# Attention with score units that mix two heads, and value products of 64 keys spread over four array tiles

### What does this kernel compute?

```python
scores = scale * np.matmul(q, k.transpose(0, 1, 3, 2))
bias = slopes[:, None, None] * (-np.abs(rel).astype(np.float32))[None, :, :]
mask = (rel >= 0) & (rel < window)
scores = np.where(mask, scores + bias[None], -1000000000.0)
scores = scores - np.max(scores, axis=-1, keepdims=True)
attn = np.exp(scores)
attn = attn / (np.sum(attn, axis=-1, keepdims=True) + 1e-09)
out = np.matmul(attn, v)
...
h = np.maximum(x @ w_in, 0.0)
x = h * h @ w_out          # first layer
h = x @ w_in
out = h * np.cos(h) @ w_out  # second layer
```

### What was edited?

- Score units. Each of the two units of a query block now holds one half of its queries from each head (`unit_of(i, h ^ half)`). Unit j=0 has head 0's lower half and head 1's upper half, as the unit of the last 64 queries does. So this unit uses the same bias table, and the table `bias_tail` is gone; the tables are built with a slope per partition.
- The last unit's scores move from the bank of the value products to a score bank, and are computed with those of block 3 (`edge_scores`). The unit order is `[8, 7, 0, 1, 3, 5, 2, 4, 6]`.
- Value products over 64 keys are issued in groups of four, one for each 64x64 quarter of the array (two key halves by two heads) instead of two.
- A pair's four fills of transposes follow each other and use four PSUM banks (two of its own, two score banks), and are followed by the value products of the pair before.
- ScalarE copies both its fills within the same step; the roundings of `T1` and `T4` move into the steps of the attention; the last copy to x moves from VectorE to ScalarE.

```diff
-ORDER = [7, 8, 1, 3, 0, 5, 2, 4, 6]
-GROUP_OF = [3, 2, 2, 2, 2, 2, 2, 1, 1]
-EARLY_UNITS = [3, 6, 9, 9]
+ORDER = [8, 7, 0, 1, 3, 5, 2, 4, 6]
+GROUP_OF = [2, 3, 3, 3, 3, 3, 3, 2, 1]
+EARLY_UNITS = [4, 6, 9, 9]
+EDGE_UNITS = 3
...
-FIRST_HI = {11: "B11", 12: "T3", 13: "B21", 14: "T2", 15: "B22"}
+FIRST_HI = {7: "B11", 10: "B21", 11: "B22", 12: "T3", 13: "T1", 14: "T2", 15: "T4"}
...
-        S_BANK, PT_BANK, O_BANK = 0, 4, 6
+        S_BANK, O_BANK = 0, 6
+        PT_BANKS = [4, 5, 2, 3]
...
-                return psum[:, O_BANK + 1, TAIL_COL:TAIL_COL + BAND]
+                return psum[:, S_BANK + 2, TAIL_COL:TAIL_COL + BAND]
...
-                    last = pe.matmul(score_of(unit_of(i, h))[HALF * half:HALF * half + HALF], q_raw[d, r, q0:q0 + HALF],
+                    last = pe.matmul(score_of(unit_of(i, h ^ half))[HALF * half:HALF * half + HALF], q_raw[d, r, q0:q0 + HALF],
...
-            def first_scores(p):
+            def edge_scores(p):
...
-                    pe.wait_ge(biased, UNITS * (p - 1) + 2)
+                    pe.wait_ge(biased, UNITS * (p - 1) + EDGE_UNITS)
+                if p >= 3:
+                    pe.wait_ge(pt_act, 2 * (p - 2))
+                    pe.wait_ge(pt_dve, 2 * (p - 2) - 1)
                 scores(p, 3).then_inc(scores_ready, 1)
+                tail_scores(p).then_inc(scores_ready, 1)
...
-                if p >= 4:
-                    pe.wait_ge(x_ready, p - 3)
-                tail_scores(p).then_inc(scores_ready, 1)
...
+                if fill == 2:
+                    pe.wait_ge(biased, UNITS * min(p + 2, PAIRS - 1) + EDGE_UNITS)
...
-                pe.wait_ge(biased, UNITS * min(p + 3, PAIRS - 1) + 5)
...
                 for i in range(1, 4):
-                    for odd in range(2):
-                        n = 2 * i + odd
-                        product(0, n, keys_at(0, HALF * n, lower), REST_AT[i] + HALF * odd, final=n == 7)
-                        block = v_first[upper, r, :] if n == 2 else keys_at(1, HALF * (n - 3), upper)
-                        product(1, n, block, REST_AT[i] + HALF * odd, final=n == 7)
+                    even, odd = 2 * i, 2 * i + 1
+                    product(0, even, keys_at(0, HALF * even, lower), REST_AT[i])
+                    product(1, even, v_first[upper, r, :] if i == 1 else keys_at(1, HALF * (even - 3), upper), REST_AT[i])
+                    product(1, odd, keys_at(1, HALF * odd, lower), REST_AT[i] + HALF, final=i == 3)
+                    product(0, odd, keys_at(0, HALF * (odd - 3), upper), REST_AT[i] + HALF, final=i == 3)
...
             for s in range(PAIRS):
-                first_scores(s)
+                edge_scores(s)
+                other_scores(s)
                 if s == 2:
                     pe.wait_ge(pool_consts, 2)
-                    transposes(0, 0)
-                other_scores(s)
-                if s > 2:
-                    transposes(s - 2, 0)
                 if s >= 2:
-                    transposes(s - 2, 1)
+                    all_transposes(s - 2)
                 if s >= 3:
                     values(s - 3)
-                if s >= 2:
-                    transposes(s - 2, 2)
-                    transposes(s - 2, 3)
...
             values(PAIRS - 2)
-            transposes(PAIRS - 1, 0)
-            transposes(PAIRS - 1, 1)
+            all_transposes(PAIRS - 1)
             hidden_product(0, 3)
-            transposes(PAIRS - 1, 2)
-            transposes(PAIRS - 1, 3)
             hidden_product(0, 4)
...
# VectorE, loop over the steps
-                if s >= 3:
-                    copy_pt(s - 3, 3)
                 for n, u in enumerate(ORDER):
-                    if s >= 1 and n == (2 if s == 1 else 5):
+                    if s >= 1 and n == (3 if s == 1 else 6):
                         invert_sums(s - 1)
...
+                    if s >= 4 and n == 6 or s == 2 and n == 8:
+                        copy_pt(s - 2, 3)
                     bias_scores(s, n, u)
```

More of the change, by code:

```diff
@@ L44 @@
 TAIL_AT = [512, 640]
-TAIL_COL = 4 * HALF
+TAIL_COL = BAND
 MAIN_AT = [[384, 1024], [768, 1152], [896, 1280], [0, 128]]
@@ L55 @@
 FIRST_T = 11
-FIRST_HI = {11: "B11", 12: "T3", 13: "B21", 14: "T2", 15: "B22"}
+FIRST_HI = {7: "B11", 10: "B21", 11: "B22", 12: "T3", 13: "T1", 14: "T2", 15: "T4"}
+FIRST_HI_ORDER = list(FIRST_HI.values())
 FIRST_LO = {12: ("T3", 0), 13: ("B11", 0), 14: ("B11", 1), 15: ("T3", 1)}
@@ L60 @@
 FIRST_PAIRS = [8, 12, 16]
+FIRST_B_PAIRS = {"B11": 2, "B21": 4, "B22": 8}
 N = 768
@@ L177, in attention_mlp_kernel @@
         bias_first = place("bias_first", [P, H, P], F32, rest_at)
-        bias_tail = place("bias_tail", [P, H // 2, BAND], F32, rest_at)
         probs2 = place("probs2", [P, UNITS, BAND], F32, rest_at)
@@ L265, in attention_mlp_kernel, with unit_of @@
         block = ctx.enter_context(nc.Block())
-        def unit_of(i, h):
-            return 1 + 2 * i + h
+        def unit_of(i, j):
+            return 1 + 2 * i + j
         def score_of(u):
             if u == TAIL:
-                return psum[:, O_BANK + 1, TAIL_COL:TAIL_COL + BAND]
-            i, h = divmod(u - 1, 2)
+                return psum[:, S_BANK + 2, TAIL_COL:TAIL_COL + BAND]
+            i, j = divmod(u - 1, 2)
             if i == 3:
-                return psum[:, S_BANK + 2 + h, 0:BAND]
-            return psum[:, S_BANK + h, SCORE_COL[i]:SCORE_COL[i] + KEYS[i]]
+                return psum[:, S_BANK + 2 + j, 0:BAND]
+            return psum[:, S_BANK + j, SCORE_COL[i]:SCORE_COL[i] + KEYS[i]]
         def probs_of(p, u):
@@ L306, in moving_lo, with hi_done @@
             return x_quarter(x_lo, t, name) if name in PLACE else xt_lo[t % 2][:, MOVING_LO[name]]
+        def hi_done(t, name):
+            return len(MOVING) * t + (HI_ORDER if t else FIRST_HI_ORDER).index(name) + 1
         def lo_done(t, name):
@@ L499, in bias_tables @@
             def bias_tables(d):
[L500 to L505, removed]
+                for j in (2 * d, 2 * d + 1):
+                    pool.tensor_scalar(bias[:, j, :], distance[:, 0:BAND], slopes[:, j:j + 1], 1.0, ALU.mult, ALU.mult)
+                    last = pool.tensor_scalar(bias_first[:, j, :], distance[:, BAND:BAND + P], slopes[:, j:j + 1], 1.0,
+                                              ALU.mult, ALU.mult)
+                last.then_inc(bias_pool, 1)
             def normalise(p):
@@ L515, in first_moving_lo @@
                 pool.wait_ge(t_done, T_READ[name])
-                pool.wait_ge(xt_hi_ready, HI_ORDER.index(name) + 1)
+                pool.wait_ge(xt_hi_ready, hi_done(0, name))
                 pool.tensor_tensor(moving_lo(0, name)[:, k, :], moving_raw(0, name)[:, k, :],
@@ L521, in _ @@
             pool.wait_ge(upper_ready, 1)
-            pool.wait_ge(slopes_ready, 1)
+            pool.wait_ge(slopes_ready, 3)
             for d in range(1, H // 2):
@@ L575, in other_scores @@
                 scores(p, 2).then_inc(scores_ready, 1)
-                if p >= 4:
-                    pe.wait_ge(x_ready, p - 3)
-                tail_scores(p).then_inc(scores_ready, 1)
             def transposes(p, fill):
                 a = probs[p % PROBS_RING]
-                o = psum[:, PT_BANK + fill % 2]
+                o = psum[:, PT_BANKS[fill]]
                 pe.wait_ge(probs_ready, UNITS * p + EARLY_UNITS[fill])
[L585 to L589, removed]
+                if fill == 2:
+                    pe.wait_ge(biased, UNITS * min(p + 2, PAIRS - 1) + EDGE_UNITS)
+                elif fill == 0 and p > 0:
+                    pe.wait_ge(pt_act, 2 * p)
+                elif fill == 1 and p > 0:
+                    pe.wait_ge(pt_dve, 2 * p)
                 def turn(at, of):
@@ L593, in turn, with turn_main @@
                     return pe.transpose(o[:, at:at + P], of, ident[:])
-                def turn_main(i, h):
-                    lo = HALF if h == 1 and i > 0 else 0
-                    return turn(MAIN_AT[i][h], a[:, unit_of(i, h), lo:lo + P])
+                def turn_main(i, j):
+                    lo = HALF if j == 1 and i > 0 else 0
+                    return turn(MAIN_AT[i][j], a[:, unit_of(i, j), lo:lo + P])
                 def turn_rest(i):
@@ L620, in transposes, with all_transposes @@
                 last.then_inc(transposed, 1)
+            def all_transposes(p):
+                for fill in range(4):
+                    transposes(p, fill)
             def values(p):
@@ L630, in values @@
                     pe.wait_ge(x_ready, p)
-                pe.wait_ge(biased, UNITS * min(p + 3, PAIRS - 1) + 5)
                 def product(h, n, block, at, first=False, final=False):
+                    rows = slice(block.base_partition(), block.base_partition() + block.shape[0])
                     return pe.matmul(psum[D * h:D * h + D, O_BANK + n % 2, HALF * (n // 2):HALF * (n // 2) + HALF],
-                                     block, m[block.base_partition():block.base_partition() + block.shape[0], at:at + HALF],
```

(108 more changed lines are left out.)

### What did one profiled run look like?

The page is one execution under the profiler, slowest core; times in us unless marked ns, Lnnn a source line. Parts: engine busy times, 40 slices in busy tenths (PEclk is TensorE's granted clock), DMA queues, the critical chain, the costliest instruction groups (busy, mean ns, idle before and its releaser), DMA issues.

```text
span 851.8 us, 16172 instructions
## 1 busy us (share of the span) xinstructions
PE 843.3 (99%) x5846; PEld 766.7 (90%) x5846; DVE 648.1 (76%) x1456; ACT 522.7 (61%) x1145; POOL 79.4 (9%) x174
## 2 busy tenths in 40 slices
PE   7999999999999999999999999999999999999998
PEld 5888999999999999999999998999899889899996
DVE  7999979787687676696776787767887777767665
ACT  7999444342353343343433787777787777787775
POOL 7779500000000000000000000000000000000000
PEclk9999999999999999999999999999999999999999
DMA  7775716647588788679768556556575655675522
GB/s 244 235 245 187 274 68 254 209 161 258 204 294 306 247 283 313 243 259 322 266 239 303 192 192 195 180 188 197 171 257 191 190 191 174 206 244 176 192 74 75
DMA packets 72190, 185.34 MB, mean 218 GB/s; under 512 B 7216, under 2 KB 19760, under 8 KB 70064
## 3 DMA queue, kind: packets, MB, share of 16 engines
q1 hardware_dynamic: 71248, 183.23, 63.9%
q10 hardware_dynamic: 864, 1.08, 0.4%
HBM read 141.82 MB, written 42.47 MB: 216 GB/s over the span
## 4 chain that ended last, share of the span: by engine, by line
PE 97%; DVE 2%; ACT 0%; issue 0%; POOL 0%; DVEq 0%
PE psum L697 41%; PE psum L731 23%; PE psum L736 15%; PE psum L738 8%; PE psum L635 4%; PE psum L593 3%; PE psum L538 2%; PE psum L547 0%; ACT probs L827 0%; PE psum L555 0%; DVE hidden_sum L1241 0%; DVE work L1290 0%; DVE probs L1114 0%; DVE g_lo L1295 0%; POOL probs L512 0%
## 5 line engine op out<-in xcount | busy, mean ns | idle before, releaser
L697 PE MATMUL psum<-xt_hi,comb 128*128 128x384 f32 x1344 | 381.6, 336 | 0.2
L697 PEld LDWEIGHTS psum<-xt_hi,comb 128*128 128x128 f32 x1344 | 246.5, 188 | 10.6 <-DVE hidden_sum L1241 0.4
L731 PE MATMUL psum<-wout,g_hi 128*128 128x512 f32 x576 | 178.4, 391 | 0.0
L1295 DVE TENSOR_TENSOR g_lo<-work,g_hi 128x384 fp32r<-128x384 f32 x192 | 102.5, 553 | 73.9 <-ACT g_hi L928 72.5
L736 PE MATMUL psum<-g_hi,wout 128*128 128x512 f32 x384 | 148.9, 391 | 0.0
L928 ACT ACTIVATE g_hi<-work 128x384 fp32r<-128x384 f32 x192 | 97.5, 519 | 69.0 <-DVE work L1290 41.1
L697 PE MATMUL psum<-x_lo,comb 128*128 128x384 f32 x384 | 128.6, 335 | 0.0
L731 PEld LDWEIGHTS psum<-wout,g_hi 128*128 128x128 f32 x576 | 107.2, 188 | 19.0
L731 PE MATMUL psum<-wout,g_lo 128*128 128x512 f32 x288 | 113.2, 393 | 0.0
L738 PE MATMUL psum<-g_hi,wout 128*128 128x256 f32 x384 | 107.5, 280 | 0.0
L840 ACT ACTIVATE part_a<-psum 128x384 f32<-128x384 f32 x48 | 23.6, 491 | 126.4 <-PE psum L697 126.4
(11 more groups left out here) (94 smaller groups left out, 1273.0 us busy)
## 6 DMA issues: line engine op xcount, KB each, us to landing
comb<-comb SPq DMA_DIRECT2D x80, 768.0 KB, 5.6
wout<-wout SPq DMA_DIRECT2D x48, 512.0 KB, 3.3
comb<-comb SPq DMA_DIRECT2D x8, 1792.0 KB, 6.9
comb<-kept SPq DMA_DIRECT2D x8, 1792.0 KB, 6.9
wout_raw<-w_out SPq DMA_DIRECT2D x48, 256.0 KB, 5.9
comb<-comb SPq DMA_DIRECT2D x40, 256.0 KB, 3.2
v_raw<-v SPq DMA_DIRECT2D x16, 512.0 KB, 3.4
raw<-w_in SPq DMA_DIRECT2D x32, 256.0 KB, 7.2
```

The source lines that it names most:

```text
L697: last = pe.matmul(psum[:, H_BANK + i % 2, 0:NH], wi, mi[:, k, :], start=first, stop=True, skip_group_check=True)
L731: last = pe.matmul(psum[:, Y_BANK + c, :], g[:, r, tok], w, start=start and m == 0, stop=True, skip_group_check=True)
L1295: dve.tensor_tensor(g_lo[:, r, cols], work[i][:], g_hi[:, r, cols].bitcast(F32), ALU.subtract)\
```

### What were the times without the change?

| | us |
|---|---|
| time, median of 3 (lowest, highest) | 853.29 (853.18, 854.99) |
| time of the profiled execution | 853.7 |
| its span in the trace | 851.8 |
| TensorE matmul busy in the span | 843.3 (99%) |
| VectorE busy | 648.1 (76%) |
| ScalarE busy | 522.7 (61%) |
| GpSimd busy, all of it within the first 98 us | 79.4 (9%) |
| busy TensorE, VectorE, ScalarE from 20 to 40 us | 20.00, 19.45, 19.60 |
| start of the first feed-forward product | 88.08 |
| start of the first L736 matmul (second product) | 105.35 |

### Did it help?

Run time stayed within half a per cent, down by 0.33%.

The changed kernel takes 850.96 us (median) against 853.45 us of the kernel before on the same chip: 2.5 us less by the medians. The ratio of the comparison is 0.9967 (95% interval 0.9955 to 0.9979), which makes 2.8 us. In a second comparison it took 851.14 against 853.48 us, ratio 0.9971 (0.9960 to 0.9983), so 2.3 us by the medians and 2.5 by the ratio. One of the first seven executions took 1677.77 us; it stands outside the comparison and has no explanation here. The profiled execution took 850.78 us, its span is 848.8 us.

What follows compares the result with a forecast made beforehand. TensorE paces the attention with VectorE and ScalarE nearly level; loop (1.6 to 2.4 us) and last value products (0.6 to 0.9) were capped by GpSimd's chain at 0 to 1.5 us, likeliest 0.8: 852.5 us, range 850.6 to 854.9.

Steps and rivals of the forecast that it cites:

- three engines are nearly level: Attention: TensorE sets the pace, a pair every 5.54 us, but VectorE and ScalarE are busy 97 to 98% of the same stretches.
- the 1.6 to 2.4 us that their idle time allowed: Attention loop: VectorE idles 0.6 and ScalarE 0.4 us in 20, leaving 1.6 to 2.4 us of gain over 80 us.
- The size of the saving on TensorE: Attention, each pair: 0.3 to 0.45 us of 5.54 less, some 5 us over 13 steady pairs if TensorE were alone.
- a switch less: TensorE in each pair: one switch less between transposes and value products saves about 0.1 us.
- GpSimd's chain of 12.4 us: End of attention: unbroken from the inverse at 85.6; last pair's transposes need all nine rows; end 0 to 1.5 us earlier.
- 0 to 1.5 us less, 0.8 in the likeliest case: Whole kernel: total saving forecast, with the end coming forward only as far as the inverse that starts GpSimd's chain.
- the last pairs' value products: Behind the loop, TensorE the limit again: three pairs' value products to gain 0.6 to 0.9 us.
- The way to the other side: Attention: VectorE or ScalarE waits for transposes' fills, 0.1 to 0.2 us a pair, GpSimd later; about 855.5 us; slower by over 0.2%: 0.25.

### Why was the prediction right, and where its sum fell short?

The main cause of the 2.5 us is that TensorE set the pace of the attention at 5.546 us a pair of heads and that the value products over 64 keys, spread over four 64x64 quarters of the array, take 0.34 us less of it than in two (from the start of the value products to the transposes behind them 2.15 us before, 1.81 after). Single weight loads show how: each quarter in use starts a load every 58 ns in both kernels, two at a time before and four after. With score units that mix the two heads and these products alone in the kernel before, the ratio was 0.9976 (0.9967 to 0.9986), against 0.9967 (0.9955 to 0.9979) and 0.9971 (0.9960 to 0.9983) for the whole change: about 2.0 of 2.5 to 2.8 us. The rest of the change (order of transposes, banks, copies, place of the last units' scores) stands for the difference of 0.4 to 0.8 us; as the intervals overlap, its size is not settled. One piece of it was seen, some 0.3 us that the second product waited for VectorE's last copy to x when the quarters came alone.

- That three engines are nearly level, and that ScalarE and VectorE stop most of TensorE's gain: right. Of at least 0.34 us a step 0.14 us were kept (5.546 to 5.404), 1.70 us in twelve steps, inside the 1.6 to 2.4 us that their idle time allowed. ScalarE went from 19.60 to 20.00 us busy in 20, and with twelve 64-key products left out in each of twelve pairs one of its steps with a rounding takes 5.42 us without a gap. In that run, with 0.4 us less of TensorE a step, the ratio was 0.9963, which the intervals don't tell from the changed kernel's.
- The size of the saving on TensorE, 0.2 to 0.35 us for the quarters and about 0.1 us for a switch less: the first was right with 0.34 us. The second was too small: from the start of the value products to what follows them it is 0.2 us less again in the loop, where scores follow them and not transposes.
- The step that failed is the last one, that the end comes forward only as far as GpSimd's chain of 12.4 us begins earlier, by 0 to 1.5 us, and the sum of "0 to 1.5 us less, 0.8 in the likeliest case" that hung on it. The measured gain is 2.5 us, outside this sum though inside the stated range (850.6 to 854.9), which reached 1.2 us below it without a term for that; that the range held is in this part luck. The chain began 1.78 us earlier and was 0.66 us shorter, as its rows on GpSimd are not of fixed length (a split of 1.71 us took 0.99, the last nine rows 4.60 and not 5.05 us). It ended 2.4 us earlier, and it was not the last pair's transposes that waited for it but 0.92 us of those of the pair before. What the sum had set aside came out: the prediction gave the loop 1.6 to 2.4 us and the last pairs' value products 0.6 to 0.9 us before it capped both by GpSimd, and the trace has 1.70 us in the loop and 0.71 us from the value products of pair 12 to the second product (2.19 us ahead at the first, 2.90 at the second). Missed was the start of the attention, 0.49 us.
- GpSimd was the right engine to look at, but not from where the prediction looked. The start of its last rows does not follow the inverse alone: once GpSimd has a split (one subtraction of 128x384) in each step, its rows come every 5.55 to 5.61 us in both kernels, and the chain of waits of the changed kernel runs over GpSimd from 67.08 us up to the wait of 0.92 us. The last step of TensorE in the loop took 5.55 us and not 5.41.
- The way to the other side, waits of VectorE or ScalarE for a fill of the transposes: it did not come in the changed kernel. A near relative did when the same 64-key products were issued evens first and odds after, for value products only 0.06 to 0.11 us longer: the steps took 5.567 us and the ratio was 0.9991 (0.9982 to 1.0001). There a circle runs over fills 3 and 4 of the transposes, value products, copy to x, VectorE's extra work and the bias of the three score units whose banks these fills use. With the extra work put ahead of the copy the ratio was 0.9979 (0.9970 to 0.9988), so about half of that loss (1.0 of 2.0 us, and 0.12 of 0.16 us in each step) was this place of the extra work and not TensorE's work. The other half, and why a step costs 0.16 us more with products only 0.11 us longer, is not fully explained; the chain of some steps also runs over ScalarE's exponentials.

The Trainium skill, "Trainium Kernel Development and Optimization", section Best Practices, says that distance from the roofline is judged by MFU (the share of peak arithmetic) and the weight loads' busy share and not by the matmuls'. This case agrees in part: weight loads were busy 16.93 us of 20 in the steps before the change, so the full matmul row left room, and matmuls that were issued more tightly saved time. But the time between a row of matmuls and its successor was taken up all the same, and the constant step of 5.546 us showed who set the pace. The Trainium skill, "TensorEngine Tiling (Array Packing)", section The Solution, names four independent tiles of 64x64. This trace agrees: two quarters took two loads every 58 ns and four quarters four, two to one in the steady stretch; over the whole row, with its start and end, it was 28 against 17 ns a load.

### What carries over to other kernels?

When several engines are within 3% of each other, a saving on the one that sets the pace is worth no more than the idle time of the next, so work that out first and then look at the stretches before and behind the loop, where the saving may count in full: here they gave 1.2 of 2.9 us. In a pipelined loop follow the circle of waits over the engines as well as each engine's busy time: an engine's extra work between a copy that waits and a result that another engine waits for can cost time even in a stretch where no engine is full (here with ScalarE busy 19.77 and VectorE 19.69 us of 20). Before a wait on the last stretch is removed by reordering, look at the fixed order of the engine that serves it: 0.92 us of waiting taken away here brought two waits of 0.95 and 0.69 us.

### What did the runs show of the hardware that was not expected?

- Over which quarters the 64-key products go mattered more than their order. Each quarter in use starts a weight load every 58 ns: two quarters together before the change (28 ns a load over the row), four after it (17 ns). With the two pairs of quarters used one after the other, six products each, the loads still came 16 ns apart. The first pair of quarters worked alone for only 0.18 us, then the loads and matmuls of the second pair ran beside its own.
- Nine rows of GpSimd's scaling of the same shapes took 3.91 us (from 40.21 on) and 6.22 us (from 83.80 on) in one trace. In the second stretch seven of them take 0.37 to 0.43 us, and two take 1.86 us (86.15 to 88.01) and 1.64 us (88.39 to 90.03); each of these two ends about 0.2 us after a run of VectorE's instructions with two inputs in SBUF (86.00 to 87.85 and 88.20 to 89.81). The kernel before shows the same (a row from 89.40 to 91.30, VectorE's splits from 89.28 to 91.09). That one holds up the other was not tested by a run of its own.
- The other way round, VectorE's small instruction ahead of the inverse (L1127, 128x9 elements) took 0.52 us and not 0.16 us in the two steps where it started some 0.5 us ahead of the end of GpSimd's split, and ended 0.03 to 0.04 us after the split (77.89 and 77.86, 83.46 and 83.42).
